# Attention and two feed-forward layers on one core: turns and scores reordered, the row weights widened by GpSimd, and four weight matrices in place of eight prepared beside the pairs

## The chip, the cores and the metric

One core of a Trainium2 chip. The time is the device time of one execution in microseconds (us); the smaller the better. The kernel before took 1030.61 us, the median of 3 runs (1030.39 to 1030.94).

## The reference

Inputs are q, k, v (4 batches, 8 heads, 576 tokens, 64 channels, float32), a memory matrix and a norm vector per head, and a gate per head. Per head:

```
scores = q k^T / 8, causal;  a = softmax(scores);  local = a v
phi(x) = (x if x > 0 else exp(x) - 1) + 1
mem = (phi(q) M_prev) / (phi(q) . z_prev + 1e-6)
attn = g * mem + (1 - g) * local,   g = sigmoid(beta)
```

The result, as 2304 tokens of 512 channels, goes through two layers, each `g(x @ w_in) @ w_out` with w_in 512x2048 and w_out 2048x512: the first with g(h) = h above 1, 0 below -1 and (h+1)^2/4 between, the second with g(h) = h sigmoid(h).

## The kernel before, in words

**Two stages.** First attention, over 16 pairs of heads (a batch and two heads); then the two layers, six tiles of 384 tokens each, 16 chunks `f` of 128 hidden channels per tile. The result of attention stays in on-chip memory, transposed, in `X`. Products of the scores and of the layers are made of three matrix products of a high and a low part each (`three_of` in `score`, `three`), so each weight matrix `W[f]` has to be split: two parts of 128x512 a matrix, each loaded into `stage` (three buffers), cast (L299) and subtracted (L301) by GpSimd. `EARLY` = 8 of the 16 matrices `W[f]` have room beside the buffers of attention and are split during the pairs, one part after each pair (`parts_beside`); the others lie where attention's buffers were, so `split_part` waits for the last result of attention (`x_free`) before f = EARLY. GpSimd's own queue issues the loads of layer 1 (`fetch`, L283), SyncE's those of layer 2 (L258).

**A pair, p, on TensorE** (the program writes every engine's order out by hand). The probabilities of pair p are transposed in blocks, into "turns" that share two PSUM banks by turns (`ring(u)`: bank 4 + u % 2); `room` makes turn u wait until turn u - 2 has been emptied, by ScalarE or VectorE. Between them stand the score products of pair p + 1. The order is: turns M0 and M1 (query blocks 0 and 1, both heads), M20 with a corner of the tail, M21 (block 2, head 1), scores 0 to 3 (L781), M30, M31, TAIL (L826), the tail's score (L788), REST (L834, L836), PHI (four transposes of the weighed phi(q), `phs`, L843), ROW (L850), then `memory` (L863) and `values` (L875), which sum the output of the pair in `xsum`. The first turn of the next pair follows. ROW spreads each row's weight 1/rowsum over the 64 channels of its head and turns it: 8 matrix products with `rw` broadcast as the stationary operand and the identity moving. `memory` waits until ScalarE has emptied PHI (L443), among others.

**VectorE** in a pair: empties M1 (`empty_second`, L639); `to_x(p - 1)` multiplies the sums of the pair before by the turned row weights into X (L646) and frees `xsum` (`x_free`); `rows` steps 0 and 1 (L611, L617: 1/rowsum into `rw[:, 0]`); the maxima of the scores of the next pair, `maximum` c = 0 to 8 (L591; c = 2 m + head; each also writes the masked scores out of PSUM), with M21's emptying (L634) and `rows` steps 2 and 3 (L622, L624: `rw[:, 1]` and `rwt`) after c = 1, and M31's after c = 3; then `low_k` (L574: subtraction of two operands in SBUF) before c = 8, `low_q` (L579) after it, and `norms` (L597 to L605).

**ScalarE**: the exponentials (L414), the other emptyings (L420 to L447), and phi's two functions (L399, L405).

**GpSimd** in iteration p: casts k and q of pair p + 2 (L308, L312), `weigh(p)` (L337, L340: phi times `rw[:, 1]`, needed by REST and PHI; it waits for `rows` step 3), `phi_whole(p + 1)` (L317, L319, L322: two sums, then the product with z), `weigh_v(p + 1)` (L330), and one part of a weight matrix.

Of the kernel before, what the change touches and what calls it, by code (L numbers as in the profile page):

```python
# [11 lines left out]
P = 128  # L12
# [5 lines left out]
def build(nc, qT, kT, qN, vN, mN, zN, bN, w_in1, w_out1, w_in2, w_out2, out):  # L18
    NPAIR = qT.shape[0]
# [3 lines left out]
    D = 64  # L23
# [9 lines left out]
    SCALE = 1.0 / float(D) ** 0.5  # L33
    EARLY = 8
    NB = 2 * FULL + 1
# [9 lines left out]
    with ExitStack() as ctx:  # L45
# [41 lines left out]
        den = sb("den", [P, NB], where=att)  # L87
        rw = sb("rw", [P, 2, NB], where=att)
        rwt = sb("rwt", [P, 2, 2], where=att)
        mden = sb("mden", [P, 4, NB], where=att)  # L90
# [40 lines left out]
        TURNS = 10  # L131
        T_M0, T_M1, T_M20, T_M21, T_M30, T_M31, T_TAIL, T_REST, T_PHI, T_ROW = range(TURNS)
        BY_ACT = [T_M0, T_M20, T_M30, T_TAIL, T_REST, T_PHI, T_ROW]
# [17 lines left out]
        phi_part, phi_sum, phi_norm = sem("phi_part"), sem("phi_sum"), sem("phi_norm")  # L151
        norm_step, row_step = sem("norm_step"), sem("row_step")
        weighed, v_done = sem("weighed"), sem("v_done")
# [46 lines left out]
        def _(sp):  # L200
# [27 lines left out]
            def load_m(p):  # L228
                if p >= 2:
                    sp.wait_ge(values_done, p - 1)  # L230
                sp.dma_start(mb[:, p % 2, :], mN[p]).then_inc(m_in[p % 2], 16)

            load_k(0)
            load_q(0)
# [6 lines left out]
            load_k(1)  # L241
            load_q(1)
            for p in range(NPAIR):
                if p + 1 < NPAIR:
                    load_n(p + 1)
                if p + 2 < NPAIR:
                    load_k(p + 2)
                    load_q(p + 2)
                if p + 1 < NPAIR:
                    load_z(p + 1)  # L250
                    load_v(p + 1)
                    load_m(p + 1)


            for u in range(2 * FC, 4 * FC):
                sp.wait_ge(w_split, u - 2)
                dst, src = weight_part(u)
                sp.dma_start(dst, src).then_inc(w_in[1][u % 3], 16)  # L258

# [20 lines left out]
        def _(pool):  # L280
            def fetch(u):
                dst, src = weight_part(u)
                pool.dma_start(dst, src).then_inc(w_in[0][u % 3], 16)  # L283

            def split_part(u):
                layer, f, half = parts[u]
                if u + 2 < 2 * FC:
                    if u:
                        pool.wait_ge(w_split, u)
                    fetch(u + 2)  # L290
                if layer == 0 and f == EARLY and half == 0:
                    pool.wait_ge(x_free, NPAIR + 1)
                if layer == 1 and half == 0:
                    pool.wait_ge(g_free, SLOTS + (TILES - 1) * FC + f + 1)
                landed(pool, u)
                if layer == 1 and f < LENT:
                    pool.wait_ge(w_hi2, 2 * f + half + 1)
                else:
                    nc.gpsimd.tensor_copy(W[f][:, 2 * half, :], stage[:, u % 3, :]).then_inc(w_hi, 1)  # L299
                    pool.wait_ge(w_hi, u + 1 if layer == 0 else u + 1 - 2 * LENT)  # L300
                nc.gpsimd.tensor_tensor(W[f][:, 2 * half + 1, :], stage[:, u % 3, :],  # L301
                                        W[f][:, 2 * half, :].bitcast(F32), ALU.subtract).then_inc(w_split, 1)
# [10 lines left out]

            def phi_whole(p):
                pool.wait_ge(phi_part, 2 * p + 2)
                both, e = phir[p % 2], phie[p % 2]
                nc.gpsimd.tensor_tensor(both[:], qn[:], both[:], ALU.add).then_inc(phi_sum, 1)  # L317
                pool.wait_ge(phi_sum, 2 * p + 1)
                nc.gpsimd.tensor_tensor(both[:], both[:], e[:], ALU.add).then_inc(phi_sum, 1)  # L319
                pool.wait_ge(phi_sum, 2 * p + 2)  # L320
                pool.wait_ge(z_in, 32 * (p + 1))
                nc.gpsimd.tensor_tensor(e[:], both[:], zb[:], ALU.mult).then_inc(phi_norm, 1)  # L322
# [10 lines left out]
            def weigh(p):  # L333
                pool.wait_ge(row_step, 4 * p + 4)
                if p:
# [5 lines left out]
                                        rwt[:, 1, :].unsqueeze(2).broadcast_to([P, 2, D]),  # L341
                                        ALU.mult).then_inc(weighed, 1)

            nc.gpsimd.memset(ident[:], 0.0).then_inc(made, 1)
# [25 lines left out]
            high_q(1)  # L370
            phi_whole(0)
            weigh_v(0)
            fetch(0)
            fetch(1)
            for p in range(NPAIR):
# [4 lines left out]
                if p + 1 < NPAIR:  # L380
                    phi_whole(p + 1)
                    weigh_v(p + 1)
# [7 lines left out]
        def _(act):  # L390
# [64 lines left out]
            for p in range(NPAIR):  # L455
# [11 lines left out]
                if more:  # L467
                    exps(p + 1, 2)
                else:
                    split_x(0, 0, 0)  # L470
                    split_x(0, 0, 1)
                empty_tail(p)
                if more:
                    exps(p + 1, 3)
                else:
                    split_x(0, 0, 2)
                    split_x(0, 0, 3)
                empty_rest(p)
                empty_phi(p)
                if more:  # L480
                    exps(p + 1, 4)
                    exps(p + 1, 5)
                empty_row(p)
                if more:
# [74 lines left out]
        def _(dve):  # L559
# [22 lines left out]
            def maximum(p, c):  # L582
# [4 lines left out]
                if m < FULL:  # L587
                    over, dst = mask[:, D + MAIN + P - n:], prob[:, e, tri(m) * P:tri(m) * P + n]
                else:
                    over, dst = mask[:, 0:S], ptail[:, D:]  # L590
                nc.vector.tensor_tensor_reduce(out=dst, in0=src, in1=over, scale=-SCALE, scalar=BIG, op0=ALU.add,  # L591
# [75 lines left out]
            for p in range(NPAIR):  # L667
                more, more2 = p + 1 < NPAIR, p + 2 < NPAIR
                empty_second(p)
                if p:  # L670
                    to_x(p - 1)
                rows(p, 0)
                rows(p, 1)
                if more:
                    maximum(p + 1, 0)
                    maximum(p + 1, 1)
                empty_main(p, T_M21, 2, 1)
                rows(p, 2)
                rows(p, 3)
                if more:  # L680
                    maximum(p + 1, 2)
                    maximum(p + 1, 3)
                empty_main(p, T_M31, 3, 1)
                if more:
                    for c in range(4, 8):
                        maximum(p + 1, c)
# [79 lines left out]
        def _(pe):  # L766
            def score(p, s):
# [6 lines left out]
                if s == 3:  # L774
                    pe.wait_ge(x_free, p)
                if s < FULL:
                    for part, (a, b_) in enumerate(three_of):
                        for e in range(2):
                            r = slice(e * D, e * D + D)
                            at, n = score_at(s, e)  # L780
                            last = nc.tensor.matmul(flat[:, at:at + n], a[r, s * P:(s + 1) * P], b_[r, D:D + n],  # L781
                                                    start=(part == 0), stop=(part == 2), skip_group_check=True)
                else:
                    pe.wait_ge(s_read, NB * p + 4)
                    at, n = score_at(s, 0)
                    for c0, c1 in ((0, HALF), (HALF, S)):
                        for part, (a, b_) in enumerate(three_of):
                            last = nc.tensor.matmul(flat[:, at + c0:at + c1], a[:, MAIN:], b_[:, c0:c1],  # L788
                                                    start=(part == 0), stop=(part == 2))
                if s:  # L790
                    last.then_inc(s_full, 1)
# [54 lines left out]
            def turn_row(p):  # L846
                room(p, T_ROW)
                for m in range(FULL):
                    for e in range(2):
                        last = nc.tensor.matmul(ring(T_ROW)[e * D:(e + 1) * D, m * P:(m + 1) * P],  # L850
                                                rw[:, 0, 2 * m + e:2 * m + e + 1].broadcast_to([P, D]), ident[:],
                                                start=True, stop=True)
                last.then_inc(t_full, 1)
# [26 lines left out]
            pe.wait_ge(made, 12)  # L880
            for s in range(FULL + 1):
                score(0, s)
            for p in range(NPAIR):
                more = p + 1 < NPAIR
                turn_both(p, T_M0, 0)
                turn_both(p, T_M1, 1)
                turn_corner(p)
                turn_one(p, T_M21, 2, 1)
                if more:
                    for s in range(FULL):  # L890
                        score(p + 1, s)
                turn_one(p, T_M30, 3, 0)
                turn_one(p, T_M31, 3, 1)
                turn_tail(p)
                if more:
                    score(p + 1, 4)
                turn_rest(p)
# [130 lines left out]
```

## Time and profile before

| | us |
|---|---|
| median of 3 runs | 1030.61 |
| the profiled execution, its own time | 1031.17 |
| its span, first to last instruction | 1029.4 |
| TensorE busy / VectorE / ScalarE / GpSimd | 1004.5 / 488.0 / 413.8 / 273.8 |
| the first layer's first product begins at | 223.15 |

The mean granted clock of TensorE was 0.994. The profile lists weight loads (PEld) and matrix products (PE) apart; the chain of waits goes back from the last instruction to what released each.

### The profile page before, as it was taken

What the parts mean: (1) busy time and instruction counts of PE and PEld (TensorE: products, weight loads), DVE (VectorE), ACT (ScalarE), POOL (GpSimd) and SP (SyncE); (2) the same over time, 40 slices, a digit from 0 to 9 for tenths busy, and PEclk for the clock granted to TensorE, in tenths of its full rate; (3) what the DMA queues carried; (4) which work ended last, traced back from release to release, by engine and by line L of the source; (5) the groups of instructions that cost most, each with busy time, mean ns of one, the idle gap of its engine ahead of it and who ended that gap; (6) DMA issues with size and microseconds to landing.
All of it is one profiled execution on the core that took longest, in us unless ns stands there. A gap on an engine that the chain in (4) does not pass through costs nothing.

```text
span 1029.4 us, 16413 instructions
## 1 busy us (share of the span) xinstructions
PE 1004.5 (98%) x6256; PEld 921.8 (90%) x6256; DVE 488.0 (47%) x1063; ACT 413.8 (40%) x935; POOL 273.8 (27%) x276
## 2 busy tenths in 40 slices
PE   4999999999999999999999999999999999999998
PEld 3777777779999999999999999999999999999997
DVE  5888888855444354443444443323223233232322
ACT  4777777753233233332333554323222222232222
POOL 6899999878400000000000565000000000000000
PEclk8999999999999999999999999999999999999999
DMA  5455555412200000000000342000000000000000
GB/s 170 141 150 148 148 147 147 123 52 83 62 1 1 1 0 0 0 0 0 1 1 1 103 124 72 1 8 24 1 31 0 0 31 0 31 1 1 32 1 31
DMA packets 30204, 48.02 MB, mean 47 GB/s; under 512 B 3264, under 2 KB 13504, under 8 KB 30144
## 3 DMA queue, kind: packets, MB, share of 16 engines
q1 hardware_dynamic: 27584, 38.81, 12.5%
q0 software_dynamic: 2560, 8.39, 3.0%
q8 instruction: 39, 0.64, 0.3%
q14 instruction: 21, 0.17, 0.1%
HBM read 42.47 MB, written 4.72 MB: 46 GB/s over the span
## 4 chain that ended last, share of the span: by engine, by line
PE 95%; DVE 2%; ACT 1%; DMA 1%; POOL 1%; issue 0%; SPq 0%; DVEq 0%; POOLq 0%; ACTq 0%
PE ps L907 26%; PE ps L906 26%; PE ps L905 26%; PE ps L875 4%; PE ps L781 3%; PE ps L801 3%; PE ps L850 2%; PE ps L863 2%; PE ps L788 1%; DVE probT L639 1%; PE ps L826 1%; PE ps L843 1%; ACT probT L422 1%; PE ps L836 0%; DMA qraw<-in_qT 0%
## 5 line engine op out<-in xcount | busy, mean ns | idle before, releaser
L907 PE MATMUL ps<-xparts,W 128*128 128x384 f32 x768 | 257.8, 336 | 0.0
L905 PE MATMUL ps<-xparts,W 128*128 128x384 f32 x768 | 257.6, 335 | 0.0
L906 PE MATMUL ps<-xparts,W 128*128 128x384 f32 x768 | 257.2, 335 | 0.0
L719 DVE TENSOR_TENSOR glo<-act_t,ghi 128x384 fp32r<-128x384 f32 x192 | 110.8, 577 | 221.0 <-ACT ghi L504 221.0
L504 ACT CAST ghi<-act_t 128x384 fp32r<-128x384 f32 x192 | 98.7, 514 | 230.1 <-PE ps L907 211.7
L301 POOL TENSOR_TENSOR W<-stage,W 128x512 fp32r<-128x512 f32 x64 | 83.0, 1306 | 324.8 <-ACT W L546 321.6
L905 PEld LDWEIGHTS ps<-xparts,W 128*128 128x128 f32 x768 | 144.2, 188 | 4.2
L906 PEld LDWEIGHTS ps<-xparts,W 128*128 128x128 f32 x768 | 144.2, 188 | 4.1
L907 PEld LDWEIGHTS ps<-xparts,W 128*128 128x128 f32 x768 | 144.1, 188 | 0.0
L905 PE MATMUL ps<-ghi,W 128*128 128x384 f32 x384 | 128.3, 334 | 0.0
L906 PE MATMUL ps<-glo,W 128*128 128x384 f32 x384 | 128.3, 334 | 0.0
L907 PE MATMUL ps<-ghi,W 128*128 128x384 f32 x384 | 128.3, 334 | 0.0
L497 ACT ACTIVATE act_t<-act_t,half_col 128x384 f32<-128x384 f32 x96 | 59.2, 616 | 167.1 <-DVE act_t L711 167.0
L907 PE MATMUL ps<-W,ghi 128*128 128x512 f32 x288 | 113.9, 396 | 0.0
L906 PE MATMUL ps<-W,ghi 128*128 128x512 f32 x288 | 113.7, 395 | 0.0
L905 PE MATMUL ps<-W,glo 128*128 128x512 f32 x288 | 111.9, 389 | 0.0
L717 DVE TENSOR_TENSOR act_t<-ps,act_t 128x384 f32<-128x384 f32 x96 | 53.4, 557 | 123.2 <-ACT act_t L501 123.2
L501 ACT ACTIVATE act_t<-ps 128x384 f32<-128x384 f32 x96 | 47.2, 492 | 117.5 <-PE ps L907 117.5
L713 DVE TENSOR_TENSOR act_t<-ps,act_t 128x384 f32<-128x384 f32 x96 | 53.5, 558 | 65.6 <-ACT act_t L497 65.6
L711 DVE TENSOR_SCALAR act_t<-ps 128x384 f32<-128x384 f32 x96 | 53.3, 555 | 57.1 <-PE ps L907 57.1
L414 ACT ACTIVATE prob<-prob,negmax 128x128 f32<-128x128 f32 (+3 forms) x128 | 71.2, 558 | 17.0 <-DVE negmax L591 17.0
L905 PEld LDWEIGHTS ps<-ghi,W 128*128 128x128 f32 x384 | 72.1, 188 | 0.1
(103 smaller groups left out, 1367.8 us busy)
## 6 DMA issues: line engine op xcount, KB each, us to landing
qraw<-in_qT SPq DMA_DIRECT2D x16, 320.0 KB, 3.2
vn<-in_vN SPq DMA_DIRECT2D x16, 320.0 KB, 5.9
kraw<-in_kT SPq DMA_DIRECT2D x16, 288.0 KB, 2.7
qn<-in_qN SPq DMA_DIRECT2D x16, 288.0 KB, 2.8
zb<-in_zN SPq DMA_DIRECT2D x32, 144.0 KB, 3.7
out_x<-ostage SPq DMA_DIRECT2D x18, 256.0 KB, 2.0
stage<-in_moe_w_in POOLq DMA_DIRECT2D x16, 256.0 KB, 3.6
stage<-in_moe_w_out POOLq DMA_DIRECT2D x16, 256.0 KB, 3.6
```

What stands on the lines that cost most here:

```text
L301: nc.gpsimd.tensor_tensor(W[f][:, 2 * half + 1, :], stage[:, u % 3, :], W[f][:, 2 * half, :].bitcast(F32), ALU.subtract).then_inc(w_split, 1)
L414: nc.scalar.activation(a, a, ACT.Exp, bias=negmax[:, p % 2, c:c + 1], scale=-1.0, accum_out=rowsum[:, p % 2, c:c + 1]).then_inc(exp_done, 1)
L497: nc.scalar.activation(a, a, ACT.Square, bias=half_col[:], scale=0.5).then_inc(a_act, 1)
L501: nc.scalar.activation(a, ps[:, f % H_BANKS, 0:TT], ACT.Sigmoid).then_inc(a_act, 1)
L504: nc.scalar.copy(ghi[:, f % SLOTS, :], a).then_inc(ghi_done, 1)
L711: nc.vector.tensor_scalar(a, h, -1.0, 1.0, ALU.max, ALU.min).then_inc(a_dve, 1)
L713: nc.vector.tensor_tensor(a, h, a, ALU.max).then_inc(h_free, 1)
L717: nc.vector.tensor_tensor(a, h, a, ALU.mult).then_inc(h_free, 1)
L719: nc.vector.tensor_tensor(glo[:, f % SLOTS, :], a, ghi[:, f % SLOTS, :].bitcast(F32), ALU.subtract).then_inc(glo_done, 1)
L905: nc.tensor.matmul(dst, w_lo_, x_hi_, start=first, stop=False)
L906: nc.tensor.matmul(dst, w_hi_, x_lo_, start=False, stop=False)
L907: return nc.tensor.matmul(dst, w_hi_, x_hi_, start=False, stop=last)
```

## The change

- `EARLY` is 4: a part after every second pair. The loads of layer 1's weights leave GpSimd's queue for SyncE's, where they stand behind the loads of the pairs.
- TensorE's order becomes M0, M1, M20, scores 0 to 3, M30, M21, first half of the tail's score, M31, second half, TAIL, REST, PHI, ROW; the numbers of M21 and M30 are exchanged, so their banks are too (M30 shares M1's, M21 shares M20's).
- VectorE does `to_x(p - 1)` before it empties M1, has c = 0 to 3 before `rows` steps 2 and 3, then c = 4, M21, M31, c = 5 to 7. ScalarE has c = 3's exponential before TAIL's emptying, and c = 5's behind ROW's.
- ROW: GpSimd copies `rw[:, 0]` widened to 64 channels into a new tile `rwide` (128x512), after `weigh(p)` and the two sums of phi for pair p + 1 and before the product with z; TensorE turns it with 4 transposes, behind a new wait for `row_wide`.

```diff
-    EARLY = 8
+    EARLY = 4
+        rwide = sb("rwide", [P, 2 * FULL, D], where=att)
...
-        T_M0, T_M1, T_M20, T_M21, T_M30, T_M31, T_TAIL, T_REST, T_PHI, T_ROW = range(TURNS)
+        T_M0, T_M1, T_M20, T_M30, T_M21, T_M31, T_TAIL, T_REST, T_PHI, T_ROW = range(TURNS)
...
@@ SyncE
+            def fetch(u):
+                if u >= 3:
+                    sp.wait_ge(w_split, u - 2)
+                dst, src = weight_part(u)
+                sp.dma_start(dst, src).then_inc(w_in[u // (2 * FC)][u % 3], 16)
+            fetch(0)
+            fetch(1)
             for p in range(NPAIR):
...
+                for u in parts_beside(p):
+                    fetch(u + 2)
-            for u in range(2 * FC, 4 * FC):
+            for u in range(2 * EARLY + 2, 4 * FC):
+                fetch(u)
@@ GpSimd
+            def widen(p):
+                if p:
+                    pool.wait_ge(t_full, TURNS * p)
+                nc.gpsimd.tensor_copy(rwide[:], rw[:, 0, 0:2 * FULL].unsqueeze(2)
+                                      .broadcast_to([P, 2 * FULL, D])).then_inc(row_wide, 1)
...
                 weigh(p)
                 if p + 1 < NPAIR:
-                    phi_whole(p + 1)
+                    phi_sums(p + 1)
+                widen(p)
+                if p + 1 < NPAIR:
+                    phi_times_z(p + 1)
                     weigh_v(p + 1)
@@ ScalarE
                     exps(p + 1, 2)
+                    exps(p + 1, 3)
...
                 empty_phi(p)
                 if more:
                     exps(p + 1, 4)
+                empty_row(p)
+                if more:
                     exps(p + 1, 5)
-                empty_row(p)
@@ VectorE
-                empty_second(p)
                 if p:
                     to_x(p - 1)
+                empty_second(p)
                 rows(p, 0)
                 rows(p, 1)
                 if more:
-                    maximum(p + 1, 0)
-                    maximum(p + 1, 1)
-                empty_main(p, T_M21, 2, 1)
+                    for c in range(4):
+                        maximum(p + 1, c)
                 rows(p, 2)
                 rows(p, 3)
                 if more:
-                    maximum(p + 1, 2)
-                    maximum(p + 1, 3)
+                    maximum(p + 1, 4)
+                empty_main(p, T_M21, 2, 1)
                 empty_main(p, T_M31, 3, 1)
                 if more:
-                    for c in range(4, 8):
+                    for c in range(5, 8):
                         maximum(p + 1, c)
@@ TensorE
             def turn_row(p):
                 room(p, T_ROW)
+                pe.wait_ge(row_wide, p + 1)
                 for m in range(FULL):
-                    for e in range(2):
-                        last = nc.tensor.matmul(ring(T_ROW)[e * D:(e + 1) * D, m * P:(m + 1) * P],
-                                                rw[:, 0, 2 * m + e:2 * m + e + 1].broadcast_to([P, D]), ident[:],
-                                                start=True, stop=True)
+                    last = nc.tensor.transpose(ring(T_ROW)[:, m * P:(m + 1) * P], rwide[:, 2 * m:2 * m + 2, :],
+                                               ident[:])
...
-                turn_one(p, T_M21, 2, 1)
                 if more:
                     for s in range(FULL):
                         score(p + 1, s)
                 turn_one(p, T_M30, 3, 0)
+                turn_one(p, T_M21, 2, 1)
+                if more:
+                    score_tail(p + 1, 0)
                 turn_one(p, T_M31, 3, 1)
+                if more:
+                    score_tail(p + 1, 1)
                 turn_tail(p)
-                if more:
-                    score(p + 1, 4)
```

## Rows read from the trace of the kernel before

**Rows 1.** The page's chain that ended last, shares of the span by line.

```profile
PE ps L907 26%; PE ps L906 26%; PE ps L905 26%; PE ps L875 4%; PE ps L781 3%; PE ps L801 3%; PE ps L850 2%; PE ps L863 2%; PE ps L788 1%; DVE probT L639 1%; PE ps L826 1%; PE ps L843 1%; ACT probT L422 1%; PE ps L836 0%; DMA qraw<-in_qT 0%
```

**Rows 2.** Windows: the 14 middle pairs; us, then busy us of PE, PEld, DVE, ACT, POOL.

```profile
34.53:212.01 177.48, 172.34 (x1695) 134.52 (x1696) 155.65 (x447) 139.13 (x392) 159.54 (x152) 1.00 0.50 141
```

**Rows 3.** Timeline, TensorE, one pair: start, duration, engine, line, operation, count [idle before].

```profile
97.85 0.64 PEld L801 LDWEIGHTS ps<-ident,prob 128*128 128x128 f32 x6
...
98.75 0.31 PEld L801 LDWEIGHTS ps<-ident,prob 128*128 128x128 f32 x3 [0.26 <-ACT probT L427]
...
99.99 0.19 PEld L781 LDWEIGHTS ps<-khi,qlo 64*128 64x128 f32 x2 [0.17 <-issue]
...
105.23 0.42 PEld L843 LDWEIGHTS ps<-ident,phs 128*128 128x128 f32 x4
...
105.82 0.85 PEld L850 LDWEIGHTS ps<-ident,rw 128*64 128x64 f32 x16 [0.17 <-ACT turned L438]
...
106.64 0.25 PEld L863 LDWEIGHTS ps<-turned,mb 128*64 128x64 f32 x4
...
110.52 0.64 PEld L801 LDWEIGHTS ps<-ident,prob 128*128 128x128 f32 x6
```

**Rows 4.** Timeline, VectorE, the same pair.

```profile
100.99 0.29 DVE L591 CUSTOM_DVE_ANT_0 prob<-ps,mask 128x128 f32<-128x128 f32 x1 [0.54 <-PE ps L781]
...
101.20 0.28 DVE L591 CUSTOM_DVE_ANT_0 prob<-ps,mask 128x128 f32<-128x128 f32 x1
...
102.08 0.16 DVE L624 TENSOR_TENSOR rwt<-rw,bd 128x4 f32<-128x4 f32 x1
...
102.16 0.42 DVE L591 CUSTOM_DVE_ANT_0 prob<-ps,mask 128x256 f32<-128x256 f32 x1
...
102.50 0.42 DVE L591 CUSTOM_DVE_ANT_0 prob<-ps,mask 128x256 f32<-128x256 f32 x1
...
106.01 1.22 DVE L574 TENSOR_TENSOR klo<-kraw,khi 128x576 fp32r<-128x576 f32 x1
```

**Rows 5.** Timeline, GpSimd, the same pair.

```profile
102.32 1.05 POOL L337 TENSOR_TENSOR phs<-phir,rw 128x512 f32<-128x512 f32 x1 [0.93 <-DVE rwt L624]
...
105.19 1.41 POOL L319 TENSOR_TENSOR phir<-phir,phie 128x576 f32<-128x576 f32 x1
...
106.68 1.81 POOL L322 TENSOR_TENSOR phie<-phir,zb 128x576 f32<-128x576 f32 x1
```

**Rows 6.** Single lines of GpSimd over the span: count, then ns least/median/most.

```profile
L299 POOL CAST W<-stage x36: 605/622/942, 33.0 to 632.6; 128x512 fp32r<-128x512 f32 x36
```

```profile
L322 POOL TENSOR_TENSOR phie<-phir,zb x16: 1404/1813/1819, 16.8 to 208.1; 128x576 f32<-128x576 f32 x16
```

```profile
L312 POOL CAST qhi<-qraw x16: 712/720/1241, 4.4 to 189.6; 128x640 fp32r<-128x640 f32 x16
```

**Rows 7.** Timeline, the first pair: scores of pair 1, and its row weights.

```profile
21.75 0.29 PEld L781 LDWEIGHTS ps<-khi,qlo 64*128 64x128 f32 x2 [0.33 <-issue]
...
24.53 0.16 DVE L624 TENSOR_TENSOR rwt<-rw,bd 128x4 f32<-128x4 f32 x1
```

**Rows 8.** Timeline, the last pair and the first product of the layers.

```profile
215.06 0.16 DVE L624 TENSOR_TENSOR rwt<-rw,bd 128x4 f32<-128x4 f32 x1
...
223.15 0.19 PEld L905 LDWEIGHTS ps<-xparts,W 128*128 128x128 f32 x1
```

**Rows 9.** The layers' start: GpSimd's cast, subtraction, SyncE's loads (KB, us to landing), TensorE's fifth chunk.

```profile
224.10 0.60 POOL L299 CAST W<-stage 128x512 fp32r<-128x512 f32 x1 [3.20 <-DVE X L646]
...
229.99 0.62 POOL L299 CAST W<-stage 128x512 fp32r<-128x512 f32 x1
```

```profile
L301 POOL TENSOR_TENSOR W<-stage,W x64: 1265/1287/1567, 33.7 to 633.6; 128x512 fp32r<-128x512 f32 x64
```

```profile
stage<-in_moe_w_in SPq DMA_DIRECT2D x16, 256.0 KB, 2.9
```

```profile
235.82 0.33 PE L905 MATMUL ps<-xparts,W 128*128 128x384 f32 x1
```

More of the change, by code:

```diff
@@ L151, in build @@
         phi_part, phi_sum, phi_norm = sem("phi_part"), sem("phi_sum"), sem("phi_norm")
-        norm_step, row_step = sem("norm_step"), sem("row_step")
+        norm_step, row_step, row_wide = sem("norm_step"), sem("row_step"), sem("row_wide")
         weighed, v_done = sem("weighed"), sem("v_done")
@@ L252, in _ @@
                     load_m(p + 1)
-            for u in range(2 * FC, 4 * FC):
-                sp.wait_ge(w_split, u - 2)
-                dst, src = weight_part(u)
-                sp.dma_start(dst, src).then_inc(w_in[1][u % 3], 16)
+                for u in parts_beside(p):
+                    fetch(u + 2)
+            for u in range(2 * EARLY + 2, 4 * FC):
+                fetch(u)
             def store(it, tile, m):
@@ L280, in _ @@
         def _(pool):
-            def fetch(u):
-                dst, src = weight_part(u)
-                pool.dma_start(dst, src).then_inc(w_in[0][u % 3], 16)
             def split_part(u):
                 layer, f, half = parts[u]
[L287 to L290, printed above, removed]
                 if layer == 0 and f == EARLY and half == 0:
@@ L312, in high_q, with phi_sums @@
                 nc.gpsimd.tensor_copy(qhi[p % 2][:], qraw[:]).then_inc(hi_done, 1)
-            def phi_whole(p):
+            def phi_sums(p):
                 pool.wait_ge(phi_part, 2 * p + 2)
@@ L319, in phi_whole, with phi_times_z @@
                 nc.gpsimd.tensor_tensor(both[:], both[:], e[:], ALU.add).then_inc(phi_sum, 1)
+            def phi_times_z(p):
+                both, e = phir[p % 2], phie[p % 2]
                 pool.wait_ge(phi_sum, 2 * p + 2)
@@ L370, in _ @@
             high_q(1)
-            phi_whole(0)
+            phi_sums(0)
+            phi_times_z(0)
             weigh_v(0)
-            fetch(0)
-            fetch(1)
             for p in range(NPAIR):
@@ L472, in _ @@
                 empty_tail(p)
-                if more:
-                    exps(p + 1, 3)
-                else:
+                if not more:
                     split_x(0, 0, 2)
@@ L589, in maximum @@
                 else:
+                    if p:
+                        dve.wait_ge(t_full, TURNS * (p - 1) + T_TAIL + 1)
                     over, dst = mask[:, 0:S], ptail[:, D:]
@@ L775, in score, with score_tail @@
                     pe.wait_ge(x_free, p)
-                if s < FULL:
-                    for part, (a, b_) in enumerate(three_of):
-                        for e in range(2):
[L779 to L783, printed above, removed]
-                    pe.wait_ge(s_read, NB * p + 4)
[L785 to L790, printed above, removed]
+                for part, (a, b_) in enumerate(three_of):
+                    for e in range(2):
+                        r = slice(e * D, e * D + D)
+                        at, n = score_at(s, e)
+                        last = nc.tensor.matmul(flat[:, at:at + n], a[r, s * P:(s + 1) * P], b_[r, D:D + n],
+                                                start=(part == 0), stop=(part == 2), skip_group_check=True)
+                if s:
+                    last.then_inc(s_full, 1)
+            def score_tail(p, half):
+                i = p % 2
+                if half == 0:
+                    pe.wait_ge(s_read, NB * p + 4)
+                at, _n = score_at(FULL, 0)
+                c = slice(half * HALF, (half + 1) * HALF)
+                for part, (a, b_) in enumerate(((qlo[i], khi[i]), (qhi[i], klo[i]), (qhi[i], khi[i]))):
+                    last = nc.tensor.matmul(flat[:, at + c.start:at + c.stop], a[:, MAIN:], b_[:, c],
+                                            start=(part == 0), stop=(part == 2))
+                if half == 1:
                     last.then_inc(s_full, 1)
@@ L847, in turn_row @@
                 room(p, T_ROW)
+                pe.wait_ge(row_wide, p + 1)
                 for m in range(FULL):
-                    for e in range(2):
-                        last = nc.tensor.matmul(ring(T_ROW)[e * D:(e + 1) * D, m * P:(m + 1) * P],
-                                                rw[:, 0, 2 * m + e:2 * m + e + 1].broadcast_to([P, D]), ident[:],
-                                                start=True, stop=True)
+                    last = nc.tensor.transpose(ring(T_ROW)[:, m * P:(m + 1) * P], rwide[:, 2 * m:2 * m + 2, :],
+                                               ident[:])
                 last.then_inc(t_full, 1)
@@ L880, in _ @@
             pe.wait_ge(made, 12)
-            for s in range(FULL + 1):
+            for s in range(FULL):
                 score(0, s)
+            score_tail(0, 0)
+            score_tail(0, 1)
             for p in range(NPAIR):
@@ L892, in _ @@
                 turn_one(p, T_M30, 3, 0)
+                turn_one(p, T_M21, 2, 1)
+                if more:
+                    score_tail(p + 1, 0)
                 turn_one(p, T_M31, 3, 1)
+                if more:
+                    score_tail(p + 1, 1)
                 turn_tail(p)
-                if more:
-                    score(p + 1, 4)
                 turn_rest(p)
```

## The prediction

> **What bounds the kernel now.** I read the page's chain first: four fifths of the span is TensorE in the layers (L905 to L907), where nothing is taken out; the lines of attention that the change touches hold most of the rest [rows 1]. In the 14 middle pairs TensorE is busy 172.34 of 177.48 us, but VectorE 155.65 and GpSimd 159.54 too [rows 2]: no engine has much room, and a wait moved onto another engine can cost. A pair takes 177.48 / 14 = 12.68 us. I then laid one pair out by its timeline. I count from its first weight load, at 97.85; the next pair's is at 110.52 [rows 3]. The scores of the next pair begin 2.14 after that zero (99.99), VectorE's first maximum 1.00 later (100.99), `rwt` is done at 102.24 = 4.39 [rows 3, 4]. ROW's loads begin at 105.82 = 7.97, `memory` at 106.64 = 8.79, and from there to the next zero there are 3.88 without a hole that the change would fill [rows 3].
>
> **The TensorE order.** M21 no longer stands before the scores. M20 begins 0.90 after zero, its three loads and the corner's one take some 0.42, and with the 0.17 that stand before the scores in any case they begin at 1.49 instead of 2.14 [rows 3]. VectorE is ready by then: `to_x` first, then M1's emptying and two small steps, all done by about 2.1, the first maximum at 2.49. M30 behind the scores has its bank long free; M31 and TAIL wait for emptyings that now have half of the tail's score before them. On TensorE alone PHI would begin near 7.1 and `memory` near 8.4 (worked out under the first rival).
>
> **The row weights.** Steps 2 and 3 of `rows` now stand behind four maxima: two spaced 0.21, two spaced 0.34, together 1.1, then 0.36 for the two steps [rows 4]. So `rwt` is done at 2.49 + 1.12 + 0.36 = 3.97, which is 0.42 earlier than 4.39.
>
> **The new wait.** `widen(p)` stands on GpSimd behind `weigh(p)`, which waits for `rwt`, and behind both sums of phi for the next pair. From `rwt`'s end (102.24) to the weighing is 0.08; from 102.32 to the end of the second sum, 105.19 + 1.41 = 106.60, is 4.28 [rows 5]. That is 4.36 before the copy can begin, although the copy needs only what was ready before any of it. Before, ROW began 105.82 - 102.24 = 3.58 after `rwt` and asked GpSimd for nothing. So even a copy that cost nothing would hold ROW up.
>
> The copy itself is not in the trace. A widened operand can be cheap and a copy has one operand: below, the product of 128x128, some 0.4, is my lower end; above, the product with a widened operand of 128x512, 1.05 [rows 5]; nearest is a cast of the same size, 0.62 [rows 6]. I take 0.60. The Trainium skill (GPSIMD Engine Reference, 3.1 Elementwise) gives about 1.8 cycles an element as GpSimd's best, 0.77 us for 512 elements; by that estimate the sum would be 2.4 us higher, but the 622 ns of the cast already lies under it.
>
> Then VectorE's `low_k`. Its row took 1.22 at 106.01, L322 behind it 1.81, while L322 has 1404 ns at its least and 1813 in the middle [rows 4 to 6]: `low_k` asks while L319 runs, gets its turn when L319 ends, and the next GpSimd operation loses 0.41. A cast is held up as well (1241 against 712 ns [rows 6]). After the change M31 is emptied at about 5.5 to 6.2 after zero and three maxima follow, so `low_k` asks at about 8.0, and L319 ends at 3.97 + 4.36 = 8.33. The operation behind it is now the copy. I take the whole 0.41; the lower end is none, if `low_k` comes after 8.33. The Trainium skill (SBUF — State Buffer, Who interferes with whom) says that a VectorE instruction with two SBUF inputs and a GpSimd instruction that reads SBUF exclude each other for a whole instruction; by that rule, the trace agrees.
>
> From `rwt` to ROW it is then 4.36 (to the end of the sum) + 0.08 between operations + 0.41 + 0.60 + 0.05 to TensorE = 5.50, so ROW begins at 3.97 + 5.50 = 9.47 instead of 7.97. Its four transposes take what PHI's four take, 0.42 to 0.44, in place of 0.82 [rows 3]; `memory` begins at 9.90 instead of 8.79. **A middle pair costs 1.11 us more** (+1.92 -0.42 -0.39), 14 of them 15.5 us. The loop closes through the next pair: the values end, then M0, M20, scores, maxima, `rwt`, GpSimd, ROW. GpSimd itself isn't full in it: it gives up half the parts and all issues and gains the copy.
>
> What was TensorE's wait before is late elsewhere: ScalarE has c = 5 to 8 behind ROW's emptying, three us from about 10.7, done at 13.7 of 13.8, and M20, which needs them, begins at 14.7. No cost, with 1 us to spare. `norms` follow L322 as before.
>
> **First and last pair.** In pair 0 the scores of pair 1 began at 21.75 and `rwt`'s last step at 24.53 [rows 7]; M21 with its wait goes, worth up to 2 us, but TensorE is slower there (two loads in 0.29, later 0.19 [rows 3, 7]) and its own chain through the turns is longer: -0.8, between 0 and -2. The last pair has neither scores nor sums: `rwt` was done at 215.06 + 0.16 = 215.22, 3.3 after its zero (110.52 and eight pairs: 211.95), and would be at 2.35 with M21's emptying behind it; the copy follows the weighing at once. TensorE's turns then decide, and PHI's emptying behind four casts of ScalarE: -0.7 of 11.2 to the first product at 223.15 [rows 8].
>
> **The weights.** Eight more parts come after attention. TensorE wants chunk 4 at 235.82, 12.7 after 223.15, and a chunk every 4.16 from there. A part costs 0.62 + 1.29, about 2.0 with small gaps, so a chunk 4.0, and chunk 4 is ready 5 us after the start; SyncE's loads land in 2.9, less than the two parts ahead of them [rows 6, 9]. Cover of 7 us: nothing. The loads moved to SyncE stand behind the pair's and wait for parts split two pairs before; 0. If they were late, see the third rival.
>
> **The sum**: 15.5 - 0.8 - 0.7 = +14.0 on the profiled execution's own 1031.17, 1045.2; that execution stands 0.56 above the median, so against the median 1030.61 I say 1044.6.
>
> **Rivals.** *First, not slower: the copy is there in time and TensorE decides.* Then M30 runs from 3.60, M21 4.03, half a score 4.34, M31 when M30 is emptied at 4.94, the other half 5.36, TAIL 5.75; TAIL is emptied at 7.03, PHI's loads begin at 7.08, and `memory` no sooner than it began after them before, 106.64 - 105.23 = 1.41 with ScalarE's emptying between [rows 3], so at about 8.45: a pair of 12.3, 14 x -0.38 - 1.5 = -6.9, **1023.7**. It decides if the copy ends 1.5 us sooner than I say; the break-even is a copy that ends 1.1 sooner, at 8.3. For it: ROW's 16 records become 4, and the row weights exist early. Against: the order of three GpSimd operations whose durations the rows hold. The Trainium skill (Perfetto Trace Analysis, Transposes) says a logical transpose should be a transpose, not a standard product; by that rule the change gains, and the trace's 0.42 against 0.85 agrees, but only of TensorE's own time. 9 in 100.
>
> *Second, about equal*: copy 0.4, `low_k` out of its way and another half us per pair found elsewhere (maxima that start sooner, emptyings in time): within 2 us of before. 6 in 100.
>
> *Third, weights late*: if parts came every 2.95 us, as they did with GpSimd's own issues (two parts from 224.10 to 229.99 [rows 9]), a chunk would take 5.9 against 4.16 and the 7.7 us of cover be gone after four chunks; 11 chunks would lose 11 x 1.76 - 7.7 = 11.7, on top: **1056**. Against: the issues are gone. 4 in 100.
>
> *Fourth*, a copy well above 1.05 us: each 0.1 more is 1.4 us, above 1052. 6 in 100.
>
> That the transposes don't do what they say I leave out: PHI's are the same instruction.
>
> **Range.** The forecast's own: copy 0.4 and no `low_k` is +0.50 a pair, 7.0 - 1.5: 1036; copy 1.05 is +1.56, 21.8 - 1.5: 1051. With a us or two for the ends and the start that is 1033 to 1053, and 75 in 100 is this case's. To leave out no more than 2 in 10 the range goes up to 1056, which takes in the third rival and half of the fourth. A measurement here tells 0.2%, 2 us, from no change: faster 0.09, same 0.06, slower 0.85.
>
> **What would show it.** ROW's loads wait for GpSimd's copy in each of 15 pairs, 1 us or more; the copy takes 0.6 to 1.0 and follows L319; a pair is 13.8; ScalarE and VectorE are idle longer; scores begin 1.5 after the first load. If ROW doesn't wait, or the copy comes before the sums are through, or the pair is under 12.7, I am wrong. If the layers show idle TensorE near 255 us, it is the weights.

## The result, and the profile after

The changed kernel takes 1050.97 us (median of 4 runs, 1050.71 to 1052.68) against 1030.7 for the kernel before on the same chip: a ratio of 1.0199, 95% interval [1.0183, 1.0216]. It is slower by 20.3 us; forecast were 14.0, inside the range 1033 to 1056. The profiled execution is the slowest of the four: 1052.68 us, a span of 1050.9, which is 21.5 more than the span before. The sums below are made against that one.

The page of the changed kernel, the chain that ended last by engine and by line (before: [rows 1]):

```profile
PE 88%; POOL 7%; DVE 2%; DMA 1%; issue 1%; ACT 1%; SPq 0%; POOLq 0%; ACTq 0%
PE ps L926 25%; PE ps L927 25%; PE ps L925 25%; PE ps L891 4%; PE ps L818 2%; PE ps L879 2%; POOL phir L320 2%; POOL phir L318 2%; PE ps L793 2%; DVE prob L605 1%; POOL rwide L351 1%; POOL phs L341 1%; PE ps L867 1%; POOL phs L344 0%; DMA kraw<-in_kT 0%
```

GpSimd now holds 7% of the chain, before it held 1%: the weighing (L341, L344), both sums of phi (L318, L320) and the copy (L351) stand in it one behind the other. The waits of the changed kernel, longest in total (who waited, for whom, us, times, longest):

```profile
POOL phs L341 <- DVE rwt L638: 45.0, 16, 4.4
PEld ps L867 <- issue: 25.9, 13, 2.0
PE ps L867 <- POOL rwide L351: 24.4, 14, 1.8
```

L867 is ROW. It waits 1.8 us for the copy in 14 pairs; there was no such wait before. GpSimd itself waits 45.0 us for `rwt`, against 17.6 before: it isn't full, it is asked too late.

One pair of the changed kernel by its timeline, TensorE's weight loads from ROW to the next pair's zero and on to the scores (before: [rows 3]):

```profile
115.68 0.42 PEld L867 LDWEIGHTS ps<-ident,rwide 128*128 128x128 f32 x4 [1.99 <-issue]
...
116.27 0.20 PEld L879 LDWEIGHTS ps<-turned,mb 128*64 128x64 f32 x4 [0.17 <-issue]
...
120.10 0.64 PEld L818 LDWEIGHTS ps<-ident,prob 128*128 128x128 f32 x6
...
121.59 0.19 PEld L793 LDWEIGHTS ps<-khi,qlo 64*128 64x128 f32 x2 [0.17 <-issue]
```

and GpSimd with VectorE's `low_k` in the same pair (before: [rows 4, 5]):

```profile
110.22 1.05 POOL L341 TENSOR_TENSOR phs<-phir,rw 128x512 f32<-128x512 f32 x1 [2.22 <-DVE rwt L638]
...
113.08 1.41 POOL L320 TENSOR_TENSOR phir<-phir,phie 128x576 f32<-128x576 f32 x1
...
114.10 1.00 DVE L586 TENSOR_TENSOR klo<-kraw,khi 128x576 fp32r<-128x576 f32 x1
...
114.42 1.14 POOL L351 COPY rwide<-rw 128x512 f32<-128x512 f32 x1
```

The zero of this pair is 106.17. The weighing begins at 110.22 = 4.05, the copy at 8.25 and ends at 9.39, ROW begins at 9.51, `memory` at 10.10, the next zero is 13.93; the scores begin 1.49 behind their zero. Forecast were 4.05, 8.41, 9.42, 9.47, 9.90, 13.79 and 1.49. The loads stood idle for 1.99 us ahead of ROW.

Where the 21.5 us are, zero by zero (each pair's first load of L818, from the timelines of both):

| | before | after | difference |
|---|---|---|---|
| zero of pair 1 | 34.45 | 33.24 | -1.2 |
| 10 pairs of 13.93, over 12.68 | 126.8 | 139.3 | +12.5 |
| 3 pairs of 15.52, 15.61, 15.62 | 38.0 | 46.75 | +8.7 |
| pair 14: 13.40 | 12.68 | 13.40 | +0.7 |
| last pair, to the layers | 11.2 | 10.3 | -0.9 |
| the layers, to the end | 806.25 | 807.9 | +1.6 |

The first row of the table is not the change's alone. In the first pair of every kernel the granted clock is down to 0.50 for a while, for about 10 us before and about 7 us here, and this zero lies anywhere from 31.46 to 34.74 in the kernels below.

The three long pairs are no part of the forecast. In windows of a pair each (span, then busy us of PE, PEld, DVE, ACT, POOL with counts, then the granted clock, DMA share, GB/s), a long pair, a usual one and a long one:

```profile
33.25:48.77 15.52, 13.68 (x113) 9.95 (x110) 11.75 (x33) 10.04 (x28) 12.24 (x13) 0.89 0.49 159
48.77:62.70 13.93, 12.10 (x113) 9.23 (x110) 11.68 (x32) 10.05 (x28) 9.25 (x9) 1.00 0.32 98
62.70:78.31 15.61, 13.77 (x113) 10.07 (x110) 11.64 (x32) 10.04 (x28) 12.14 (x12) 0.89 0.46 137
```

In half-microsecond windows inside the third, after ROW's wait ended at 72.20:

```profile
72.50:73.00 0.50, 0.50 (x6) 0.32 (x6) 0.50 (x1) 0.10 (x1) 0.50 (x1) 1.00 0.60 198
73.00:73.50 0.50, 0.50 (x4) 0.14 (x2) 0.50 (x1) 0.50 (x2) 0.50 (x2) 0.93 0.91 318
73.50:74.00 0.50, 0.50 (x6) 0.39 (x4) 0.50 (x1) 0.50 (x3) 0.50 (x1) 0.50 0.20 74
...
76.50:77.00 0.50, 0.50 (x10) 0.48 (x8) 0.00 (x0) 0.00 (x0) 0.50 (x1) 0.65 0.89 291
77.00:77.50 0.50, 0.50 (x10) 0.44 (x8) 0.00 (x0) 0.00 (x0) 0.50 (x2) 1.00 0.74 207
```

The granted clock goes from 1.00 to 0.50, that is from 2.4 to 1.2 GHz, about a microsecond after the wait, and stays there through most of `memory` and `values`, some 3.2 us; the pair is 1.65 us longer. It happened in 3 of the 14 pairs that have the same wait. Before, the clock was 1.00 over the 14 pairs [rows 2].

### The profile page after: what moved, and what is told of

The parts are those of the page before. It is cut to its first block, busy times and chain, and to the rows that moved or that the text cites. A ratio compares the mean times of both kernels' runs of the same rounds, so it can differ in the third digit from the quotient of the medians.

```text
span 1050.9 us, 16076 instructions
## 1 busy us (share of the span) xinstructions
PE 1005.3 (96%) x6064; PEld 918.1 (87%) x6064; DVE 496.6 (47%) x1063; ACT 415.6 (40%) x935; POOL 264.1 (25%) x260
## 4 chain that ended last, share of the span: by engine, by line
PE 88%; POOL 7%; DVE 2%; DMA 1%; issue 1%; ACT 1%; SPq 0%; POOLq 0%; ACTq 0%
PE ps L926 25%; PE ps L927 25%; PE ps L925 25%; PE ps L891 4%; PE ps L818 2%; PE ps L879 2%; POOL phir L320 2%; POOL phir L318 2%; PE ps L793 2%; DVE prob L605 1%; POOL rwide L351 1%; POOL phs L341 1%; PE ps L867 1%; POOL phs L344 0%; DMA kraw<-in_kT 0%
## 5 line engine op out<-in xcount | busy, mean ns | idle before, releaser
L926 PEld LDWEIGHTS ps<-glo,W 128*128 128x128 f32 x384 | 72.1, 188 | 0.6 <-issue 0.6
```

Source lines behind the costliest of these rows:

```text
L926: nc.tensor.matmul(dst, w_hi_, x_lo_, start=False, stop=False)
```

## The experiments

The theory at this point: the chain rwt, weighing, two sums, copy, ROW sets the pair, the falls of the clock come with ROW's wait, and the rest of the change is a small gain. All kernels were compared with the kernel before on the same chip.

**The copy behind the weighing** (changed kernel, one move on GpSimd):

```diff
                 weigh(p)
+                widen(p)
                 if p + 1 < NPAIR:
                     phi_sums(p + 1)
-                widen(p)
-                if p + 1 < NPAIR:
                     phi_times_z(p + 1)
```

> The changed kernel with the copy of the row weights moved up on GpSimd, from behind the two sums of phi to right behind the weighing. Theory (the chain rwt, weighing, two sums, copy, ROW sets the pair at 13.93 us, and TensorE's lowered clock in three pairs follows from the waits in it): the copy ends 2.9 us sooner, ROW does not wait, no pair has a granted clock near 0.5, a pair takes 12.3 to 12.8 (VectorE's norms may become the end of it), time 1023 to 1031. Rival A (the new orders of TensorE and VectorE are themselves slower): a pair stays above 13.4, time above 1043. Rival B (the clock falls for another reason): pairs of 12.3 to 12.8, but some 1.65 longer, time 1028 to 1036.

Measured: 1025.73 us, ratio 0.9952 [0.9936, 0.9969]. All 14 pairs take 12.36 or 12.37, ROW waits for nobody, no clock falls. The theory holds, both rivals fall: one move turns the loss of 20 us into a gain of 5, and it stays 2 us short of the first rival's 1023.7. GpSimd in one pair of it:

```profile
110.87 1.05 POOL L341 TENSOR_TENSOR phs<-phir,rw 128x512 f32<-128x512 f32 x1 [0.98 <-DVE rwt L637]
111.87 0.40 POOL L344 TENSOR_TENSOR phs<-phir,rwt 128x128 f32<-128x128 f32 x1
112.21 0.61 POOL L351 COPY rwide<-rw 128x512 f32<-128x512 f32 x1
112.78 1.40 POOL L318 TENSOR_TENSOR phir<-qn,phir 128x576 f32<-128x576 f32 x1
```

The same copy takes 0.61 here and 1.14 above.

**ROW as before, no copy** (changed kernel; the orders and the weights stay changed):

```diff
-                pe.wait_ge(row_wide, p + 1)
                 for m in range(FULL):
-                    last = nc.tensor.transpose(ring(T_ROW)[:, m * P:(m + 1) * P], rwide[:, 2 * m:2 * m + 2, :],
-                                               ident[:])
+                    for e in range(2):
+                        last = nc.tensor.matmul(ring(T_ROW)[e * D:(e + 1) * D, m * P:(m + 1) * P],
+                                                rw[:, 0, 2 * m + e:2 * m + e + 1].broadcast_to([P, D]), ident[:],
+                                                start=True, stop=True)
...
-                widen(p)
```

> The changed kernel with ROW as it was, 8 matrix products straight from the row weights, and no copy on GpSimd; the orders and the weights stay changed. Theory: ROW waits for nobody, memory starts when PHI is emptied, some 8.45 to 8.6 after a pair's zero, a pair takes 12.4, time 1024 to 1027. Rival A (the orders are slower): above 1031. Rival C (the weights prepared after attention cost): attention gets shorter but TensorE idles by over 1 us in the layers.

Measured: 1025.06 us, ratio 0.9948 [0.9931, 0.9965]; pairs of 12.40. So the new orders are worth 0.28 a pair, and the four transposes, even with the copy in time, 0.04: 12.36 against 12.40. Over the whole kernel that is not seen (1025.73 with them, 1025.06 without), because the layers take 807.7 us with them and 806.3 without (see the last experiment). TensorE has no idle time in the first layer here, so rival C falls too. TensorE's 0.4 us less work in ROW mostly lets `memory` wait longer for PHI's emptying. The waits of the kernel with the copy behind the weighing show it; L878 is `memory`, L454 the emptying of PHI:

```profile
PE ps L878 <- ACT turned L454: 4.9, 15, 0.3
```

**`low_k` later** (changed kernel, on VectorE):

```diff
-                if more2:
-                    low_k(p + 2)
                 if more:
                     maximum(p + 1, 8)
                 if more2:
+                    low_k(p + 2)
                     low_q(p + 2)
```

> The changed kernel with VectorE's subtraction low_k moved behind the maximum c = 8, so that it asks while the copy is already running. Theory: the copy takes 0.5 to 0.65 instead of 1.10, a pair 13.4 to 13.5, 6 to 7 us in all: 1043 to 1045, clock falls unchanged or fewer. Rival (the copy is simply slow): 1.1 as before, time 1050 to 1052.

Measured: 1043.98 us, ratio 1.0123 [1.0106, 1.0139]; usual pairs 13.40, three of 15.03 or 15.04. The copy by its line (count, ns least/median/most), in the changed kernel and then in this one:

```profile
L351 POOL COPY rwide<-rw x16: 611/1142/1146, 27.4 to 236.5; 128x512 f32<-128x512 f32 x16
```

```profile
L351 POOL COPY rwide<-rw x16: 607/612/616, 28.5 to 230.6; 128x512 f32<-128x512 f32 x16
```

It is 0.53 a copy and 0.53 a pair, as the chain says. The copy isn't slow: it is shut out while VectorE subtracts two SBUF operands (the row of `low_k` above, 114.10 to 115.10, begins 0.32 ahead of the copy's). The rule that the Trainium skill gives (SBUF — State Buffer, Who interferes with whom) holds for a one-operand copy on GpSimd as well. Pair 14 of the changed kernel is the same experiment by accident: it has no `low_k`, and takes 13.40.

**TensorE kept busy in the wait** (changed kernel; the transposes' result is written over by ROW):

```diff
                 room(p, T_ROW)
+                for m in range(16):
+                    nc.tensor.transpose(ring(T_ROW)[:, (m % 4) * P:(m % 4 + 1) * P], ident[:], ident[:])
                 pe.wait_ge(row_wide, p + 1)
```

> The changed kernel with 16 transposes of the identity, about 1.7 us of work whose result is written over, in the 2.0 us that TensorE waits for the copy. Theory of the clock (it falls in three pairs because TensorE stands idle in each): the falls to 0.5 vanish, each gave 1.65 us, time 1045 to 1047, pairs 13.93. Rival (the clock falls for another reason): three long pairs as before, 1050 to 1052.

Measured: 1048.22 us, ratio 1.0169 [1.0152, 1.0186], some 2 us above the middle of what was expected. Between the two profiled executions (1052.68 and 1048.10) the falls give 5.0, the layers 1.6 and the usual pairs 0.7; against it stand 1.7 in the last pair, where the 16 transposes have no wait to fill (12.0 to the layers instead of 10.3), 0.3 in pair 14 and 0.7 at the start: 4.6 in all. The expectation took three falls off the median of runs that, by their times, may have had fewer, and did not have the other terms. The pairs are what was asked for: 13 of 13.87 to 13.89 and none longer, at a granted clock of 1.00 from the first of the 14 to the last:

```profile
33.92:228.07 194.15, 193.32 (x1754) 153.64 (x1751) 161.78 (x446) 140.62 (x392) 146.22 (x137) 1.00 0.42 120
```

With the same chain and useless work in the hole the falls are gone in this profiled execution, and its four runs lie within 0.8 us (those of `low_k` later, with the hole, within 5.4): the falls come with the hole. Why 3 of 14 pairs fall and not others this doesn't say.

**The row weights alone** (kernel before, with `rwide`, `widen` behind the two sums, and the 4 transposes; the diff is that part of the change).

> The kernel before with the row weights alone changed: the copy on GpSimd behind the two sums, and 4 transposes in place of 8 products; orders, EARLY and loads as before. Theory (the chain from rwt through GpSimd sets the pair): rwt at 4.39 after zero, 5.5 to ROW, 0.6 and 3.85 to the next zero, a pair of 14.3 to 14.4, 25 us more, and perhaps two or three clock falls of 1.65: 1055 to 1061. Rival (the new orders carry part of the loss): below 1050.

Measured: 1066.89 us, ratio 1.0341 [1.0325, 1.0357], above the range expected. The usual pair is 14.36 to 14.38, as forecast; but six pairs of 16.01 to 16.06 stand among them, where I had counted on two or three. A seventh fall lies in the last pair, which takes 12.86 at a granted clock of 0.87, against 11.21 at 1.00 before; the waits ahead of it are 1.0 and 0.3 us. The profiled span is 37.2 us longer than before: 33.2 in the 14 pairs, 1.65 in the last, 0.3 at the start, and 2.0 in the layers, which the expectation did not have. The whole attention of it, last column but two the clock:

```profile
34.74:245.45 210.71, 178.93 (x1529) 132.65 (x1527) 163.73 (x447) 140.73 (x392) 169.38 (x167) 0.95 0.43 120
```

The wait is 2.0 us long here, 1.8 in the changed kernel, 1.3 with `low_k` later, and there are six, three and three falls in the 14 pairs. The difference to the changed kernel's 13.93 is what the new orders return in this chain, 0.44 a pair; 0.42 was forecast, by the earlier `rwt`.

**The weights alone** (kernel before with EARLY = 4 and all loads on SyncE's queue; again that part of the change).

> The kernel before with four matrices beside the pairs and all loads on SyncE's queue, nothing else. Theory: nothing that TensorE waits for changes, pairs 12.68, time 1029.5 to 1031.5; if the code of the loop is fetched once more in the first layer as in the changed kernel, 1.5 more. Rival (weights late or loads in each other's way): pairs over 12.75 or TensorE idle in the layers, above 1033.

Measured: 1031.62 us, ratio 1.0005 [0.9996, 1.0014]: no change that can be told; pairs of 12.67 and 12.68. The rival falls. GpSimd's 0.7 us of issue a part, gone from its queue, buys nothing that can be told.

**The copy first**, ahead of the weighing, waiting only for what it reads:

```diff
             def widen(p):
+                pool.wait_ge(row_step, 4 * p + 2)
                 if p:
                     pool.wait_ge(t_full, TURNS * p)
...
+                widen(p)
                 weigh(p)
                 if p + 1 < NPAIR:
                     phi_sums(p + 1)
-                widen(p)
-                if p + 1 < NPAIR:
                     phi_times_z(p + 1)
```

> The changed kernel with the copy ahead of the weighing on GpSimd, waiting for the second step of the rows only, in the time in which GpSimd waits for rwt. Theory: as with the copy behind the weighing, a pair of 12.36, since memory waits for PHI's emptying by ScalarE and not for ROW: 1024 to 1026. Rival (GpSimd's later work was still late with the copy behind the weighing): a pair under 12.3, 1023 or less.

Measured: 1025.88 us, ratio 0.9949 [0.9936, 0.9963]; pairs 12.36. As behind the weighing: once the copy is in time, earlier is worth nothing.

**Values ahead of memory**, on the kernel with the copy behind the weighing. What is left there is the wait for PHI's emptying. `values` doesn't read PHI, so it can be its cover:

```diff
-                memory(p)
                 values(p)
+                memory(p)
...
             def memory(p):
                 pe.wait_ge(m_in[p % 2], 16 * (p // 2 + 1))
-                pe.wait_ge(x_free, p + 1)
-                if p + 1 < NPAIR:
-                    pe.wait_ge(s_read, NB * (p + 1) + 8)
                 pe.wait_ge(ev_act, len(BY_ACT) * p + BY_ACT.index(T_PHI) + 1)
...
-                                         turned[:, 0, c0:c1], start=True, stop=False, skip_group_check=True)
+                                                turned[:, 0, c0:c1], start=False, stop=True, skip_group_check=True)
+                last.then_inc(values_done, 1)
...
             def values(p):
                 pe.wait_ge(v_done, p + 1)
+                pe.wait_ge(x_free, p + 1)
+                if p + 1 < NPAIR:
+                    pe.wait_ge(s_read, NB * (p + 1) + 8)
+                pe.wait_ge(ev_act, len(BY_ACT) * p + BY_ACT.index(T_TAIL) + 1)
...
-                                                    probT[:, e, j, at:c1], start=False, stop=((j + 1) * P >= c1),
+                                             probT[:, e, j, at:c1], start=(j == 0), stop=False,
```

> The copy behind the weighing, and values ahead of memory on TensorE, so that the emptying of PHI has the 32 records of values as its cover instead of ROW alone. Theory (with ROW in time, the 0.33 that memory waits for PHI's emptying is what is left): a pair of 12.0 to 12.1, 4 to 5 us less than with the copy behind the weighing: 1020.5 to 1022.5. Rival (VectorE, which begins the multiplication into X as soon as its norms are through, is the next bound): 12.3, 1025.

Measured: 1022.53 us, at the upper end of what was expected, ratio 0.9919 [0.9906, 0.9933]; a second time 1021.97, ratio 0.9913 [0.9899, 0.9926]; pairs of 12.05. This kernel beats both, the one before by 8.5 and 9.0 us. From ROW to the products of its pair:

```profile
112.63 0.47 PEld L866 LDWEIGHTS ps<-ident,rwide 128*128 128x128 f32 x4
113.34 0.23 PEld L892 LDWEIGHTS ps<-probT,vn 128*64 128x64 f32 x4 [0.24 <-issue]
...
116.04 0.23 PEld L875 LDWEIGHTS ps<-turned,mb 128*64 128x64 f32 x4
```

Nothing is waited for but the 0.24 between; with the copy behind the weighing it was 0.54 there. Here the four transposes in place of eight products could show in the time, but no kernel with values first and the eight products was run.

**Code padded** (twice). The layers take 1.6 us longer in the changed kernel though nothing in them was touched. In its first layer TensorE stands idle once at 380 to 381 and once at 384 (us of the span):

```profile
381.27 0.19 PEld L925 LDWEIGHTS ps<-xparts,W 128*128 128x128 f32 x1 [1.02 <-issue]
...
384.15 0.19 PEld L926 LDWEIGHTS ps<-glo,W 128*128 128x128 f32 x1 [0.65 <-issue]
```

and the page counts more packets in the queue of instructions (changed kernel; 39 before):

```profile
q8 instruction: 46, 0.75, 0.3%
```

All kernels with 46 had layers of 807.7 to 808.5, where I read them; those with 39 (before, no copy, weights alone, the filled one) 806.25 to 806.3. Two kernels above tell what it doesn't come from: the row weights alone, with the old orders and the old EARLY, have the 46 packets and layers of 808.3, and the filled one, with the whole change and its 4 transposes of ROW, has 39 and 806.25.

The packets can also be placed in time. TensorE's program for the first layer is a loop of two passes and a third pass written out behind it (`pe.Fori(0, TILES // 2 - 1)`); the jump back to its start comes where the 1.02 us stand. From 370 to 515, the end of the first pass and the second, the changed kernel has

```profile
q8 instruction: 10, 0.16, 0.5%
```

and the kernel before has none at the same place, 350 to 495. Four of the ten come close together, at 376.5, 378.5, 381.7 and 386.1, around the two idle times; the others come 16 to 22 us apart. So the second pass is fetched again in the one kernel and not in the other.

Idle waits between the products of `values` were to shift the code back.

```diff
                             nc.tensor.matmul(xsum[e * D:(e + 1) * D, at:c1], vn[:, p % 2, j, e, :],
...
+                            pe.wait_ge(made, 12)
+                            pe.wait_ge(made, 11)
```

> Values ahead of memory as before, with 32 waits per pair for a semaphore that is long at its value between the products of values: instructions that do nothing and only shift the layers' code, by as many as the 16 transposes of the identity did. Theory (the 1.6 us that the layers take longer in the changed kernel come with seven more fetches of instructions, which depend on where the loop's code lies): q8 back from 46 to 39 fetches, layers 806.3 instead of 807.9 us, no 1.0 us of idle TensorE in the first layer, pairs 12.05 if the waits cost nothing: 1.6 less in all. Rival (the 1.6 us come with the order of the work): 807.9 again.

> Values ahead of memory once more, beside the padded one on the same chip: 1022 to 1023, pairs 12.05, layers 807.9.

Measured: 1023.39 with the padding against 1021.97 without, ratios 0.9926 [0.9912, 0.9939] and 0.9913 [0.9899, 0.9926]; pairs 12.15, 47 fetches, layers 807.7. As a third wait was added:

> The padded kernel with one more idle wait after each product of values. The first padding added 256 instructions to the profile's count (16333) and kept the stall; the kernels without it count 16413 or more. Theory (place of the layers' code): this one counts about 16590, q8 has 39 fetches again, the layers take 806.3, TensorE has no 1.0 us of idle time in the first layer; pairs 12.15 to 12.3. Rival (the stall comes with the 4 transposes of ROW or the new order, not with the place of the code): 46 or 47 fetches and 807.7 to 807.9.

Measured: 1023.45 us, ratio 0.9924 [0.9908, 0.9941]; the count of instructions stayed at 16333, so the third wait never became an instruction; 47 fetches again, layers 808.5. What was expected of the shift didn't come, but the shift wasn't the one meant either: 256 instructions, to 16333, where the kernels without the stall count 16413 and more. The first padding added 16 instructions a pair for 32 waits, so of two waits in a row only one was counted. What is shown is that the stall goes with the fetches, in number and in place. That TensorE waits for them, and that the length of the code ahead of the loop decides, stays a guess.

## Why the prediction was right

**The new wait** was the deciding step, and it held in every number: 4.36 from `rwt` through weighing and sums, then the copy. ROW began at 9.51 after zero for 9.47. Moving the copy alone took 25 us out; filling the hole left the 13.9.

**The copy** was taken at 0.60 and measured 0.61, the cast of the same size being the right row; the 1.8 cycles an element (0.77) of the Trainium skill (GPSIMD Engine Reference, 3.1 Elementwise) were too much, as that row had said. **`low_k`** was taken at 0.41 and measured 0.53; L322's loss in the trace before [rows 6] was the right kind and a little small; that the copy began at 8.25 and not at 8.41 made good for it, and it ended at 9.39 for 9.42.

**The TensorE order**: scores 1.49 after zero and the weighing at 4.05, both as forecast. Measured alone it gives 0.44 in this chain and 0.28 where ROW is in time (12.40).

**The transposes**: forecast was 0.43 from ROW to `memory`, measured 0.59 (115.68 to 116.27), 0.17 of it idle ahead of `memory`. The pair adds up to a hundredth: ROW 0.04 later than forecast, `memory` 0.16 behind that, and 0.05 less from there to the next zero (3.83 for 3.88), 13.93 for 13.79.

**The first rival** named 1023.7 for the copy in time; it measured 1025.7 and 1025.9. Its own rows do not give its pair of 12.3: 7.08 + 1.41 is 8.49 and not 8.45, and with 3.88 behind it the pair is 12.37 and the time 1024.8. Measured were 12.36. The layers took 1.4 more, and the start and the last pair gave 1.2 more than the 1.5 forecast. Its place of decision, the end of the copy, was right: with it moved, the sign turned.

**The weights** cost and gave nothing, as costed. **First and last pair**: -1.2 and -0.9 for -0.8 and -0.7; by what is said of pair 1's zero above, the first of these agrees by luck as much as by its reasons.

**What failed** is the size of the sum, +14.0 for a measured +20.3. It multiplies one pair's price by 14 and so takes a hole of 2 us on TensorE as two microseconds and no more. It cost its engine's clock as well, 3 x 1.65 = 5.0 us. The layers' 1.6 us had no term either. (The sentence "No cost" on ScalarE's later exponentials held.) The profiled excess of 21.5 against 14.0 is these 5.0, the layers' 1.6 and 1.4 from pairs of 13.93, less 0.6 at both ends. The other three runs are 1.7 to 2.0 us shorter than the profiled one, about the price of one fall; they have no profile that would say so, and the first pair's clock can differ as well. The range held all this because it had room for a copy of up to 1.05 us and no term for the clock or the layers: that part of the fit is luck.

## What to carry to other kernels

On an in-order queue a small operation costs the time of everything that stands ahead of it: before work is moved to an engine that "has room", write down what releases it, what it stands behind and who waits for it, and put it at the first place where its operands are ready. Work saved on the busiest engine is worth only what its next wait lets through: 0.4 us less of ROW gave 0.04. What covered the wait behind it, `values` ahead of `memory`, gave 0.31 a pair. And a new repeating hole of one to two microseconds on TensorE can bring more than its length; look at the granted clock pair by pair.

## What the runs showed of the hardware that I had not expected

TensorE's granted clock fell from 1.00 to 0.50 for some 3 us after single waits of 1.3 to 2.0 us between busy stretches, in 3 or 6 of 14 like pairs, 1.65 us each time; in the profiled executions with waits of 0.3 us or with useless transposes in the wait it did in none of the 14. And the same loops took 807.7 to 808.5 us in kernels with 46 or 47 packets in the instruction queue and 806.3 in those with 39, with TensorE idle 1.0 and 0.65 us at two places of the first layer. In the changed kernel they stand at the start of the loop's second pass, around which it has 10 such packets and the kernel before none; why it fetches them again stays open.
